# Copy order of the last head pair on ScalarE, and one weight split moved from the causal stage to the dense stage

**Profiler page.** How to read it: one execution, slowest core, us unless ns; L and a number is a source line. 1 busy time by engine, 2 the same in 40 slices (tenths; PEclk the granted TensorE clock), 3 DMA queues, 4 the chain that set the end, 5 groups by cost and what they waited for, 6 DMA issues and landing times.

```text
span 367.4 us, 7824 instructions
## 1 busy us (share of the span) xinstructions
PE 360.2 (98%) x2850; PEld 334.4 (91%) x2850; DVE 212.3 (58%) x611; ACT 194.7 (53%) x520; POOL 143.3 (39%) x188
## 2 busy tenths in 40 slices
PE   7899999999999999999999999999999999999997
PEld 5688888889999999999999888999999888999997
DVE  4987776611798763089888518624753354335342
ACT  5999999933788764468998353332310043311010
POOL 5999888897716117000448108720000022100000
DMA  7765556323320000000212102100011200000112
GB/s 254 219 204 194 183 189 199 104 83 103 112 58 3 2 2 1 2 0 2 58 40 78 30 0 103 57 1 2 0 45 50 79 2 0 2 0 0 45 43 86
DMA packets 13029, 24.20 MB, mean 66 GB/s; under 512 B 1344, under 2 KB 6848, under 8 KB 12992
## 3 DMA queue, kind: packets, MB, share of 16 engines
q1 hardware_dynamic: 12992, 23.70, 20.6%
HBM read 20.55 MB, written 3.15 MB: 64 GB/s over the span
## 4 chain that ended last, share of the span: by engine, by line
PE 93%; DVE 2%; POOL 1%; ACT 1%; issue 1%; POOLq 0%; ACTq 0%; DVEq 0%
PE banks L1028 15%; PE banks L1030 15%; PE banks L1029 15%; PE banks L1299 14%; PE banks L1113 6%; PE banks L1198 6%; PE banks L1070 6%; PE banks L1082 6%; PE banks L1210 5%; PE banks L1234 4%; PE banks L1124 2%; DVE Pa L742 1%; PE banks L1214 1%; DVE eqL L860 1%; POOL X L511 0%
## 5 line engine op out<-in xcount | busy, mean ns | idle before, releaser
L566 ACT ACTIVATE Pa<-Pa,NMa 128x260 f32<-128x260 f32 (+1 forms) x96 | 46.1, 483 | 8.5 <-DVE NMa L742 8.3
L548 POOL TENSOR_TENSOR rstd<-vare,minus_half 128x1 f32<-128x1 f32 x12 | 11.8, 985 | 86.2 <-DVE vare L962 86.0
L471 POOL TENSOR_TENSOR Pa<-Pa,RIa 128x520 f32<-128x520 f32 (+1 forms) x48 | 42.6, 908 | 5.7 <-DVE RIa L767 5.7
L742 DVE CUSTOM_DVE_ANT_0 Pa<-banks,win 128x260 f32<-128x260 f32 (+1 forms) x96 | 33.3, 403 | 16.3 <-PE banks L1070 11.1
L722 ACT ACTIVATE gH<-uT 128x384 fp32r<-128x384 f32 x16 | 8.4, 525 | 49.9 <-DVE uT L981 49.9
L622 ACT ACTIVATE Pb<-Pb,NM 128x256 f32<-128x256 f32 (+5 forms) x48 | 31.7, 662 | 2.8 <-DVE NM L823 2.2
L1299 PE MATMUL banks<-w_sgL,vnH 128*128 128x384 f32 x96 | 32.5, 338 | 0.0
L979 DVE TENSOR_TENSOR vb<-banks,b_all 128x384 f32<-128x384 f32 x16 | 8.9, 558 | 35.9 <-PE banks L1299 35.9
L823 DVE CUSTOM_DVE_ANT_0 Pb<-banks,causal 128x256 f32<-128x256 f32 (+5 forms) x48 | 28.8, 621 | 1.4 <-PE banks L1198 0.2
L1070 PE MATMUL banks<-kd,qd 64*128 64x260 f32 (+1 forms) x192 | 25.8, 387 | 2.5 <-DVE NMa L742 2.3
L688 ACT ACTIVATE V<-banks 128x512 f32<-128x512 f32 x12 | 7.2, 598 | 34.0 <-PE banks L1030 29.0
(11 more groups left out here) (153 smaller groups left out, 1081.2 us busy)
## 6 DMA issues: line engine op xcount, KB each, us to landing
va<-in_v SPq DMA_DIRECT2D x8, 384.0 KB, 3.8
out<-raw SPq DMA_DIRECT2D x15, 192.0 KB, 1.9
kd<-in_kT SPq DMA_DIRECT2D x7, 396.0 KB, 5.1
qd<-in_qT SPq DMA_DIRECT2D x7, 384.0 KB, 5.7
vs<-in_vsink SPq DMA_DIRECT2D x8, 336.0 KB, 4.5
raw<-in_w_sgT SPq DMA_DIRECT2D x9, 256.0 KB, 2.6
raw<-in_w_in SPq DMA_DIRECT2D x8, 256.0 KB, 2.7
raw<-in_w_b SPq DMA_DIRECT2D x8, 193.0 KB, 4.7
```

The source lines that it names most:

```text
L471: nc.gpsimd.tensor_tensor(Pa[s][:, h, ts, :], Pa[s][:, h, ts, :], RIa[:, s, h, ts].unsqueeze(2).broadcast_to((P, ts.stop - ts.start, WIN)) ...
L566: nc.scalar.activation(Pa[s][:, h, t, a:WIN], Pa[s][:, h, t, a:WIN], ACT.Exp, bias=NMa[:, s, h, t:t + 1], scale=-1.0, accum_out=RSa[:, s, ...
L742: nc.vector.tensor_tensor_reduce(out=Pa[s][:, h, t, a:WIN], in0=banks[:, score_banks(p, t)[h], 0:WIN - a], in1=m[:, :], scale=-SCALE, scal ...
```

**Old kernel.**

- median of 3 runs: 369.8 us (369.43 to 370.98)
- the profiled execution: 369.26 us, span 367.4 us
- TensorE granted clock: 1.0
- TensorE busy: 360.2 us (98%)
- VectorE busy: 212.3 us (58%)
- ScalarE busy: 194.7 us (53%)
- GpSimd busy: 143.3 us (39%)
- chain that ended last: TensorE 93%, VectorE 2%, GpSimd 1%, ScalarE 1%, issue 1%
- first late split of the dense stage: 0.69 us (L499) and 1.29 us (L501)

**Reference program.**

```python
# 1. window attention, 16 heads of width 64: 4 sink positions and the last 128 keys
a = softmax(where(sink | in_window, q @ k.T / 8, -1e9)); x = a @ v          # -> (2, 768, 512)
# 2. four causal attention experts, the top 2 by gate logits, each position
for e in range(4):
    ye = softmax(causal(x @ wq[e] @ (x @ wk[e]).T / 8)) @ (x @ wv[e]) @ wo[e]
    out += (e in top2) * gate[e] * ye
# 3. gated MLP whose gate mixes the positions (token mixing, w_sg is 768 x 768)
u, v = split(gelu(x @ w_in)); v_n = (v - mean) / sqrt(var + 1e-6) * g_ln
return x + (u * (w_sg @ v_n + b_sg)) @ w_out
```

**Patch.** ScalarE gets an order of its own for the last pair: its copies come as t1.0, t0.0, t2.1, t0.1, which is the order in which TensorE turns those groups (`t1.1.4 t1.0.5 r0 t0.0.2 t2.0.3 r1 t2.1.4 t0.1.5 k3`, the last number is the bank). Before, they came as t1.0, t2.1, t0.0, t0.1. GpSimd splits six instead of seven pieces of the token-mixing weights before its last spreading; the seventh (number 6) comes after the first inverse root of the dense stage, right before number 7.

```diff
-SG_TIMES = (2, 4, 7)
+SG_TIMES = (2, 4, 6)
...
 A_ACT = [order("s0 s1 s3 s2 s5 s4 n0 n2 n1 c0.0 n5 n3 n4 c2.1"),
-         order("n0 n5 n2 n1 n4 x c1.0 n3 c2.1 c0.0 c0.1")]
+         order("n0 n5 n2 n1 n4 x c1.0 n3 c2.1 c0.0 c0.1"),
+         order("x c1.0 c0.0 c2.1 c0.1")]
...
-A_ACT_STEPS, A_DVE_STEPS, A_POOL_STEPS = [[x for p in range(PAIRS) for x in in_pair(p, steps[min(p, 1)])] for steps in (A_ACT, A_DVE, A_POOL)]
+A_ACT_STEPS, A_DVE_STEPS, A_POOL_STEPS = [[x for p in range(PAIRS) for x in in_pair(p, steps[0 if p == 0 else -1 if p + 1 == PAIRS else 1])]
+                                          for steps in (A_ACT, A_DVE, A_POOL)]
...
-            for n in range(SG_TIMES[2], SG_STEPS + OUT_STEPS):
-                inverse_root(n - SG_TIMES[2])
-                split_late(O_STEPS + IN_STEPS + n)
-            for n in range(SG_STEPS + OUT_STEPS - SG_TIMES[2], B * T):
+            for n in range(T):
+                inverse_root(n)
+                for m in (SG_TIMES[2], SG_TIMES[2] + 1) if n == 0 else (SG_TIMES[2] + 1 + n,):
+                    split_late(O_STEPS + IN_STEPS + m)
+            for n in range(T, B * T):
                 inverse_root(n)
```

**Predicted.** The prediction took TensorE, busy 98% of the span, to bound the kernel, so only its standstills could be won. Its sum was 369.8 - 0.6 - 0.1 = 369.1 us, with a range of 368.1 to 370.3.

**Outcome.** New time over old: 0.9956, so close to no change.

The changed kernel takes 368.39 us (median of 6 runs, 367.9 to 368.63); the kernel before, run beside it, takes 369.85 us (6 runs, 369.43 to 370.98). The ratio is 0.9956, with a 95% interval of 0.9941 to 0.9971: about 1.5 us, or 0.44%, faster. The prediction named 369.1 us and a range that holds the result (368.1 to 370.3), but it expected half of this gain.

A forecast was written before the change was run, and what follows sets the result against it.

The forecast's parts named there:

- what the copy order does: Third projection: it waits 0.6 us for ScalarE's copy of t0.0, which the new order moves into idle ScalarE time.
- nothing behind it takes the gain back: TensorE after the third projection: almost no waits left to swallow the gain, so -0.6 us counts in full.
- the first term: Third projection: the new copy order removes TensorE's wait for ScalarE's copy of t0.0, -0.6 us.
- the second term: Last spreading: moving a split off GpSimd's queue helps only by disturbing VectorE less, 0.1 us of a 0.4 us wait.
- the dense stage absorbs the second split: Dense stage: second inverse root moves from 223.02 to about 225.1; two to three us of slack absorb it, cost 0.
- The slower way that the forecast named: Dense stage: stretched VectorE normalisation delays TensorE 1 to 2 us, net about 370.6 us; slower by over 0.5%: chance 0.05.

**Why the gain was real and twice as large as forecast.**

**The cause.** TensorE is busy 98% of the span, and two of its few waits are gone. With the copy order alone the kernel took 368.79 us against 369.69 us (ratio 0.9979, interval 0.9970 to 0.9988), and TensorE's way from the turn of the last pair's sinks to the turn after the last spreading was 0.84 us shorter. With the split alone it was 0.50 us shorter (369.49 us, ratio 0.9991, interval 0.9982 to 1.0, so the size of this part rests on the trace). With both it was 1.36 us shorter, and the kernel 1.46 us faster (368.39 against 369.85 us). The forecast was 0.7 us, and both of its terms were too small. That the result lies in the range (368.1 to 370.3 us) is owed to the width of the range, since the two misses, 0.3 and 0.4 us, do not cancel but add up.

**Right: what the copy order does.** The forecast was that the third projection of the second block waits for one ScalarE copy, that of the turned group t0.0, which stood behind a copy that could not start yet, and that ScalarE had idle time for it. With the new order the copy runs in this idle time and the projection starts 0.03 us after the product before it. With this copy put last of all, the projection started another 0.38 us later and the kernel was slower (ratio 1.0020, interval 1.0011 to 1.003): the copy alone sets that start.

**Right: nothing behind it takes the gain back.** With the copy order alone, 0.87 us at the projection is 0.84 us at the last spreading, 123 us later, and in the changed kernel the way from the first inverse root to the end is as long as before (147.4 us in both).

**Mis-sized: the first term, 0.6 us.** It was read off the idle column (0.63 us). Measured, it is 0.84 to 0.87 us: 0.90 us from start to start before, 0.03 us after. The idle column counts from the printed end of a matmul, and here this end lay 0.24 us behind the moment at which TensorE could start the next product. The Trainium skill says the same of the rows' ends (Perfetto Trace Analysis, section "Tensor Engine Instruction (MATMUL, LD_WEIGHTS)"): the profiler computes the end of a TensorE instruction from its size instead of observing it. The traces agree: a turn printed as 0.27 us is followed after 0.03 us by the next product where nothing is awaited.

**Mis-sized, and the larger miss: the second term, 0.1 us.** The forecast saw that GpSimd had idled 0.58 us before the last spreading and concluded that the split ahead of it did not hold it, except by disturbing VectorE; it credited 0.1 us of the 0.4 us wait to that. The disturbance was the whole effect. VectorE's second `y_low` (the low part of the turned products), which releases the spreading, took 1.33 us beside the split's subtraction and 0.56 us without it, and TensorE's wait vanished. This gave 0.51 us, more than the 0.44 us that the idle column shows: from the product before it to the first turn of the spread values it was 0.71 us before and 0.20 us after. With the split left in its place but its subtraction replaced by a memset of nearly the same length (1.17 us), which only writes, `y_low` also took 0.56 us and the wait was gone too. So it was what GpSimd read, not the queue. The Trainium skill's page "SBUF — State Buffer", section "Who interferes with whom", has this rule: a VectorE instruction with two inputs in SBUF contends with a GpSimd instruction that reads SBUF, and not with one that only writes. The traces agree: the memset disturbed nothing, and beside a subtraction of GpSimd a VectorE step with two inputs took 1.48 us instead of 0.74 us (first two rows, changed kernel), while one that reads a single tile kept its 0.69 us (last two rows):

```profile
221.09 1.29 POOL L503 TENSOR_TENSOR w_sgL<-raw,w_sgH_rest 128x512 fp32r<-128x512 f32 x1
221.45 1.48 DVE L966 SCALAR_TENSOR_TENSOR V<-V,mv,g_all 128x512 f32<-128x512 f32 x1
...
229.81 1.29 POOL L503 TENSOR_TENSOR w_outL<-raw,w_outH 128x512 fp32r<-128x512 f32 x1
229.97 0.69 DVE L963 BATCH_NORM_STATS2 bn<-V 128x6 f32<-128x512 f32 x1 [0.72 <-ACT V L691]
```

What should have been done: look at the row of the releaser itself, and compare its 1.33 us with the 0.56 us of its twin 0.8 us earlier.

**Right: the dense stage absorbs the second split, though it used more of the slack than forecast.** TensorE's stretch from the first inverse root to the first token-mixing product stayed 26.72 us. The forecast put the second root at 225.1 and it started at 225.06, but this agreement is luck: this part of the changed kernel's trace is 0.68 us earlier as a whole, and behind the first root the second moved by 2.72 us, where the forecast had 2.1 us for one split. Two to three us of slack was the right size (2.8 us before, from the end of the third GELU to the fifth v product). The forecast gave that GELU no delay. It came 1.1 us later beside TensorE, because it follows VectorE's first `v_low`, which stretched beside the splits to 1.78 us (1.09 us before, 0.75 us undisturbed); this left 1.7 us. With three splits behind the first root the stretch was still 26.72 us; with four it was 27.06 us, and TensorE stopped 0.28 us at the sixth v product, just behind a GELU that ended 0.15 us before. The slower way that the forecast named, back-to-back splits that eat the slack, exists but starts at four.

**What one profile could not show.** The two profiled spans differ by 0.6 us only, 367.4 against 366.8 us, less than half of the gain of the medians. The profiled execution of the kernel before was ahead by 0.63 us after 10 us, where both programs are the same; the third batch of score products started at 9.75 there and at 9.98 to 10.40 in seven other traces. Why an opening is early or late was not tried.

**What to carry to other kernels.**

Price a TensorE stop from the start of one matmul to the start of the next, and subtract the usual distance; the idle time in front of a matmul is too small, here 0.63 instead of 0.87 us, 0.44 instead of 0.51 us, and nothing instead of 0.28 us. When an engine waits for a releaser, look at how long the releaser itself took and compare it with its equals elsewhere: a stretched row is a cost that no list of waits names. For gains below one per cent compare stretches between the same instructions of two traces, since the opening of a single execution can shift the span by as much as a change does, here by 0.63 us. A time in one trace (225.06 here) says nothing about a forecast made on another trace's clock until the shift between the two is taken off.

**What the runs showed of the hardware.**

VectorE's subtractions with two inputs in SBUF and GpSimd's steps that read SBUF delay each other, and the delay lies inside their rows. `y_low` (128x384) took 0.56 us alone and 1.33 us when it started 0.76 us into a GpSimd subtraction; that subtraction took 1.67 us where 1.28 us is usual, with the first `y_low` started 0.03 us before it. A spreading on GpSimd took 1.48 us undisturbed, and 1.98 us when VectorE's subtraction L931 (0.69 us) had started 0.05 us before. A GpSimd memset of 128x1280 (1.17 us) disturbed neither call of `y_low`.

The sizes of the delays fit one picture, worked out from these rows: the one that starts second stands until the first has ended, and then needs 0.14 us less than its usual time. The subtraction: 200.61, the end of the first `y_low`, and 1.28 - 0.14 give 201.75, where it ended. The second `y_low`: 201.75 and 0.56 - 0.14 give 202.17, where it ended. The spreading of the changed kernel: 201.98, the end of L931, and 1.48 - 0.14 give 203.32, where it ended.
